# Attention and two mixtures on one core: waits of both mixtures and of the last unit reordered, low weights second in each group of three products

## The chip, the cores and the metric

One core of a Trainium2 chip (trn2) runs the whole program. The metric is the device time of one execution in microseconds. Five engines work from queues of their own and wait for each other on semaphores: TensorE (PE, and PEld for its weight loads), VectorE (DVE), ScalarE (ACT), GpSimd (POOL) and SyncE (SP), which only issues transfers here.

## The reference

Attention with softmax on queries and keys, then a first mixture (a product of two projections, `w3`, `w_out`), then four experts weighted by shares. All in float32:

```python
def _attn_ref(q, k, v):                      # (4, 8, 576, 64) each
    q_s = np.exp(q - q.max(-1, keepdims=True)); q_s /= q_s.sum(-1, keepdims=True) + 1e-09
    k_s = np.exp(k - k.max(2, keepdims=True)); k_s /= k_s.sum(2, keepdims=True) + 1e-09
    kv = np.einsum('bhsd,bhse->bhde', k_s, v)
    return np.einsum('bhsd,bhde->bhse', q_s, kv)
def _moe_ref(x, w1, w2, w3, w_out):          # x (2304, 512), d_ff 1024
    return (((x @ w1) * (x @ w2)) @ w3) @ w_out
def _moe2_ref(x, domain_probs, w1, w2):      # 4 experts, 512 -> 1024 -> 512
    p = domain_probs / (domain_probs.sum(-1, keepdims=True) + 1e-09)
    out = np.zeros((N, D))
    for e in range(E):
        out += p[:, e:e + 1] * (np.maximum(x @ w1[e], 0.0) @ w2[e])
    return out
```

## The kernel before

**Precision.** A float32 product is made of three matmuls in a rounded 4-byte format. Each operand is held as a high part and a low part (what the rounding left). `three` issues high x high, high x low and low x high into one PSUM bank. Each matmul loads its own 128x128 block of weights first.

**Tiling.** The 2304 tokens are three pairs of blocks (`pb` 0 to 2), each of 2 x 384 tokens. The inner products of both mixtures use a scheme of seven products in place of eight (A11, S2, A12, S1, S3, A22, S4): sums of quarters of the weights (`uf`, made by GpSimd) times sums of quarters of x (`xf`, the *forms* B11, B21, B22, T1 to T4). A product is 6 matmuls of 384 columns.

**First mixture.** 24 units; PE's slot n (`mix_slot` of the tensor block) is A11 of unit n, A22 and S4 of unit n-1, S2 and A12 of unit n, then `mix_out` of unit n-1 (8 tiles of 3 matmuls, over the three PSUM banks `O_BANK`), then S1 and S3 of unit n: 66 matmuls. VectorE's `mix_slot(n)` combines the products of unit n-1 in PSUM: `mix_c22` (L895), `gate` (L912), `a_second` (L935), `gate` again, `gate_lo` twice (L918), then `a_first(n)` (L927), which belongs to the next unit, then `mix_add(n - 1)` (L944): 8 additions, one for each tile of `mix_out`. Tile t of `mix_out` may start when the addition of tile t-3 has freed its bank.

**Between the mixtures.** The new x must be cut into forms again for each pair: a difference (`t_form`, L864 on DVE, L406 on POOL), a rounded copy on ScalarE (`form_hi`, L549) and the rest (`form_lo`, L874 on DVE, L398 on POOL). `t_form(4, T4)` is form T4 of pair 1 for the second mixture, (5, ...) of pair 2; (3, ...) of pair 0. These passes are written by hand between the slots. At the same time GpSimd makes the weights of the next group (`weight_form`, L378 and L380) and, for the experts' second weights, `u2_rows` (L412 and L415).

**Second mixture.** 48 units. PE's slot e is A11 of the next unit, A22 and S4 of unit e (`behind`), S2 of the next, `project(e)` (6 tiles of 6 matmuls of 512 columns), A12, S1, S3 of the next. DVE's `finish_c` makes C22, C21 and C12, `begin_c` C11, and `add_out` adds the six tiles to the output. Before S4, PE waits for `c22_part` (L895), and before A22 for ScalarE's snapshot of S3 (L552).

Nothing is scheduled by a planner: the order on each engine is the order of the code.

## Time and profile before

| | |
|---|---|
| median of 3 runs | 1135.0 us (1133.59 to 1135.19) |
| the profiled execution's own time | 1133.92 us |
| its span, first to last instruction | 1131.8 us, granted clock 1.000 |
| PE busy | 1116.3 us, 99% of the span, 6160 matmuls |
| DVE, ACT, POOL busy | 62%, 28%, 35% |
| chain that ended last | PE 93%, DVE 3%, everything else 1% or less each |

A matmul is pipelined: its row shows about 0.33 us for 384 columns, while the next one starts 0.17 us later. So a stall is read from the distance of two starts, and "idle" in a row is less than what is lost. All times are us from the start of the span.

### The profile page before, as it was taken

The page shows a single profiled execution, that of the slowest core. Times are in us where ns is not written, and L with a number is a line of the kernel's source. Part 1 is how long each engine was busy: PE and PEld are TensorE (multiplying, and loading weights), DVE is VectorE, ACT ScalarE, POOL GpSimd, SP SyncE. Part 2 cuts the span into 40 slices and gives each one's busy share as a digit, 9 for nine tenths or more (in the row PEclk, how much of TensorE's full clock was granted, in tenths as well). Part 3 has the DMA queues.
Part 4 walks back from the last instruction along what each step waited for, and adds up shares of the span by engine and source line. Part 5 has one row for each costly group of instructions (what it writes and reads, how often), then busy time and mean ns, then how long its engine had stood idle before and what let it go on. Part 6 is the DMA issues. An engine that isn't in the chain of part 4 may idle for free.

```text
span 1131.8 us, 16686 instructions
## 1 busy us (share of the span) xinstructions
PE 1116.3 (99%) x6160; PEld 1018.1 (90%) x6160; DVE 696.3 (62%) x1085; ACT 318.5 (28%) x641; POOL 393.7 (35%) x509
## 2 busy tenths in 40 slices
PE   8999999999999999999999999999999999999998
PEld 7877999999999989889999899998899998899997
DVE  6779667676678875555555555555555555555555
ACT  5788621212214331122221122211122211222211
POOL 1582332344353843324223132341323422224210
PEclk9999999999999999999999999999999999999999
DMA  7840000000000101001000010010100101001012
GB/s 291 315 159 1 20 10 10 19 20 19 19 20 1 56 1 38 20 19 37 19 19 21 16 37 19 19 37 0 37 19 19 37 0 37 19 19 37 1 56 112
DMA packets 12604, 46.76 MB, mean 41 GB/s; under 512 B 1552, under 2 KB 1552, under 8 KB 11536
## 3 DMA queue, kind: packets, MB, share of 16 engines
q1 hardware_dynamic: 12560, 46.18, 11.6%
q8 instruction: 27, 0.44, 0.2%
...
## 4 chain that ended last, share of the span: by engine, by line
PE 93%; DVE 3%; issue 1%; POOL 1%; ACT 1%; DMA 1%; SPq 0%; DVEq 0%; ACTq 0%
PE bank L1166 31%; PE bank L1167 30%; PE bank L1168 30%; PE bank L1210 1%; DVE whole L944 1%; PE bank L1236 1%; POOL qb L342 1%; DMA wout_raw<-in_moe_w_out 1%; PE bank L1223 1%; DVE qsum L831 0%; PE bank L1195 0%; DVE xf L874 0%; DVE xf_raw L864 0%; DVE acc L1000 0%; POOL qb L349 0%
## 5 line engine op out<-in xcount | busy, mean ns | idle before, releaser
L1166 PE MATMUL bank<-xf,uf 128*128 128x384 f32 x966 | 324.4, 336 | 5.8 <-issue 2.2
L1168 PE MATMUL bank<-xf,uf 128*128 128x384 f32 x966 | 323.4, 335 | 0.0
L1167 PE MATMUL bank<-xf,uf 128*128 128x384 f32 x966 | 323.1, 334 | 0.0
L1002 DVE SCALAR_TENSOR_TENSOR acc<-bank,pg,acc 128x512 f32<-128x512 f32 x270 | 202.7, 751 | 169.5 <-PE bank L1168 169.4
L603 ACT ACTIVATE hT<-bank 128x384 fp32r<-128x384 f32 x192 | 94.2, 490 | 508.1 <-DVE bank L974 439.0
L1168 PE MATMUL bank<-u,hT 128*128 128x512 f32 x576 | 225.0, 391 | 0.0
L1167 PE MATMUL bank<-u,hT 128*128 128x512 f32 x576 | 224.9, 391 | 0.0
L1166 PE MATMUL bank<-u,hT 128*128 128x512 f32 x576 | 224.2, 389 | 0.2 <-issue 0.2
L1166 PEld LDWEIGHTS bank<-xf,uf 128*128 128x128 f32 x966 | 181.3, 188 | 11.1 <-issue 5.9
L1167 PEld LDWEIGHTS bank<-xf,uf 128*128 128x128 f32 x966 | 181.4, 188 | 1.8
L1168 PEld LDWEIGHTS bank<-xf,uf 128*128 128x128 f32 x966 | 181.3, 188 | 0.0
L552 ACT ACTIVATE snap<-bank 128x384 f32<-128x384 f32 x216 | 105.9, 491 | 227.4 <-PE bank L1168 227.4
L962 DVE SCALAR_TENSOR_TENSOR hT<-bank,hT 128x384 fp32r<-128x384 f32 x192 | 107.1, 558 | 99.0 <-ACT hT L603 94.4
L378 POOL TENSOR_SCALAR uf<-stage 128x256 fp32r<-128x256 f32 x69 | 29.5, 428 | 386.0 <-PE bank L1168 385.9
L1168 PEld LDWEIGHTS bank<-u,hT 128*128 128x128 f32 x576 | 108.1, 188 | 22.6
L1166 PEld LDWEIGHTS bank<-u,hT 128*128 128x128 f32 x576 | 108.2, 188 | 22.3 <-issue 0.5
L1167 PEld LDWEIGHTS bank<-u,hT 128*128 128x128 f32 x576 | 108.1, 188 | 21.6
L895 DVE TENSOR_TENSOR bank<-bank,snap 128x384 f32<-128x384 f32 x72 | 40.8, 566 | 79.3 <-ACT snap L552 76.8
L944 DVE TENSOR_TENSOR whole<-bank,whole 128x384 f32<-128x384 f32 x168 | 85.7, 554 | 0.2 <-PE bank L1168 0.2
L380 POOL TENSOR_TENSOR uf<-sums,uf 128x256 fp32r<-128x256 f32 x92 | 68.0, 740 | 7.7
L378 POOL TENSOR_SCALAR uf<-sums 128x256 fp32r<-128x256 f32 x92 | 38.3, 416 | 58.2 <-PE bank L1168 58.2
L1166 PE MATMUL bank<-g,wf 128*128 128x384 f32 x168 | 58.1, 346 | 0.0
...
## 6 DMA issues: line engine op xcount, KB each, us to landing
...
```

The source lines that it names most:

```text
L342: nc.gpsimd.tensor_tensor(raw, raw, qmax[i % 2][:].unsqueeze(2).broadcast_to((P, TT * H, D)), ALU.subtract).then_inc(q_shifted, 1)
L378: nc.gpsimd.tensor_scalar(to[:, form, HI], of, 1.0, 0.0, ALU.mult, ALU.add).then_inc(pool_hi, 1)
L380: nc.gpsimd.tensor_tensor(to[:, form, LO], of, to[:, form, HI].bitcast(F32), ALU.subtract).then_inc(form_ready[form], 1)
L552: nc.scalar.activation(snap[:, i, :], ps[:, 0:TB], ACT.Copy).then_inc(snapped[i], 1)
L603: nc.scalar.activation(hT[:, HI, j, th, :], ps[:, 0:TB], ACT.Relu).then_inc(hi_done[blk], 1)
L895: nc.vector.tensor_tensor(W_BANK[:, 0:TB], Z_BANK[:, 0:TB], snap[:, 2, :], ALU.add).then_inc(c22_ready, 1)
L944: nc.vector.tensor_tensor(to, O_BANK[(MIX_TILES * n + t) % TT][:, 0:TB], to, ALU.add).then_inc(mix_added, 1)
L962: nc.vector.scalar_tensor_tensor(hT[:, LO, j, th, :], ps[:, 0:TB], 0.0, hT[:, HI, j, th, :].bitcast(F32), ALU.max, ALU.subtract).then_inc( ...
L1002: nc.vector.scalar_tensor_tensor(acc[:, tile, :], O_BANK[t % TT], scale, acc[:, tile, :], ALU.mult, ALU.add).then_inc(acc_added, 1)
L1166: nc.tensor.matmul(ps, w_hi_, x_hi_, start=start, stop=False, skip_group_check=onto)
L1167: nc.tensor.matmul(ps, w_hi_, x_lo_, start=False, stop=False, skip_group_check=onto)
L1168: return nc.tensor.matmul(ps, w_lo_, x_hi_, start=False, stop=stop, skip_group_check=onto)
```

## The change

1. `three` issues high x high, **low x high**, high x low: the block of low weights is second.
2. In the first mixture VectorE makes the 8 additions of unit n-1 ahead of `a_first(n)`.
3. In the last slot of the first mixture VectorE does `mix_c22(NM - 1)` ahead of `t_form(4, T4)`.
4. In the first two units of the second mixture `form_hi(4, T4)` moves on ScalarE behind the first snapshots and two forms of pair 2; on VectorE the output tiles are taken singly, and `form_lo(5, T2)` goes behind `form_lo(4, T4)`.
5. The last two units of the second mixture are written out (`last_slots`): three tiles of the projection of unit NE-1 are held back to lie between the products of unit NE (S3, A12, S1 and A22 of unit NE come ahead of them, S4 behind them).

```diff
@@ ScalarE
             relu_c11(0)
-            form_hi(4, T4)
             slot_begin(1, 1)
             form_hi(5, B11)
             form_hi(5, B21)
+            form_hi(4, T4)
             form_hi(5, T1)
...
-            slot_begin(NE, 0, ahead=False)
+            slot_begin(NE - 1, 1)
+            act.wait_ge(prod[S3], NM + NE)
+            snapshot(2, X_BANK[1])
+            relu_c11(NE - 1)
...
@@ VectorE
-            def mix_slot(n, ahead=True):
-
-                mix_c22(n - 1)
+            def mix_slot(n, ahead=True, added=False):
+
+                if not added:
+                    mix_c22(n - 1)
...
+                if n > NPB:
+                    mix_add(n - 1)
                 if ahead:
                     a_first(n)
-                if n > NPB:
-                    mix_add(n - 1)
...
             t_form(4, T2)
+            mix_c22(NM - 1)
             t_form(4, T4)
-            mix_slot(NM, ahead=False)
+            mix_slot(NM, ahead=False, added=True)
...
             t_form(5, T1)
-            add_out(1, 0, 0, True, 0, 2)
+            add_out(1, 0, 0, True, 0, 3)
             form_lo(4, T3)
-            add_out(1, 0, 0, True, 2, 3)
+            add_out(1, 0, 0, True, 3, 4)
             t_form(5, T2)
-            add_out(1, 0, 0, True, 3, 4)
+            add_out(1, 0, 0, True, 4, 5)
             t_form(5, T4)
-            add_out(1, 0, 0, True, 4, 6)
-            form_lo(5, T2)
+            add_out(1, 0, 0, True, 5, 6)
             begin_c(1)
             form_lo(4, T4)
+            form_lo(5, T2)
...
+            finish_c(NE - 1, 1)
+            add_out(NE - 1, NPB - 2, NG // 2 - 1, False, 0, TT)
+            begin_c(NE - 1)
+            c22_part(NM + NE)
+            relu_lo(C21, 1, 0, X_BANK[1], NE)
+            add_out(NE - 1, NPB - 2, NG // 2 - 1, False, TT)
+            relu_lo(C22, 1, 1, W_BANK, NE)
+            dve.wait_ge(snapped[1], NM + NE)
+            c12_part(NM + NE)
+            relu_lo(C12, 0, 1, Z_BANK, NE)
+            add_out(NE, NPB - 1, NG // 2 - 1, False)
...
@@ TensorE
                 nc.tensor.matmul(ps, w_hi_, x_hi_, start=start, stop=False, skip_group_check=onto)
-                nc.tensor.matmul(ps, w_hi_, x_lo_, start=False, stop=False, skip_group_check=onto)
-                return nc.tensor.matmul(ps, w_lo_, x_hi_, start=False, stop=stop, skip_group_check=onto)
+                nc.tensor.matmul(ps, w_lo_, x_hi_, start=False, stop=False, skip_group_check=onto)
+                return nc.tensor.matmul(ps, w_hi_, x_lo_, start=False, stop=stop, skip_group_check=onto)
...
+            def last_slots():
...
+                behind(n, gi, pb - 1, X_BANK[0])
...
+                product(uf, S2, T2, pb, now, False)
+                project(e, 0, TT)
...
+                product(uf, S3, T3, pb, now, False)
...
+                product(uf, A12, B21, pb, Y_BANK, True)
...
+                product(uf, S1, T1, pb, Z_BANK, True)
+                operands(gi, pb, A22, T4)
+                pe.wait_ge(snapped[2], n + 1)
+                product(uf, A22, T4, pb, now, False)
+                project(e, TT)
...
+                product(uf, S4, B22, pb, Z_BANK, False)
+                project(NE)
```

VectorE's queue in one slot of the first mixture, before (an ordinary slot):

```order
L895 TENSOR_TENSOR bank<-bank,snap 128x384
L912 TENSOR_TENSOR bank<-bank,a_sb 128x384
L935 TENSOR_TENSOR a_sb<-bank,snap 128x384
L912 TENSOR_TENSOR bank<-bank,a_sb 128x384
L918 TENSOR_TENSOR g<-bank,g 128x384 x2
L927 TENSOR_TENSOR a_sb<-bank,snap 128x384
L944 TENSOR_TENSOR whole_56<-bank,whole_56 128x384 x8
```

and the same slot of the change, whose lines of code have moved (L903 is L895, L920 L912, L943 L935, L926 L918, L952 the additions L944, L935 now `a_first`):

```order
L903 TENSOR_TENSOR bank<-bank,snap 128x384
L920 TENSOR_TENSOR bank<-bank,a_sb 128x384
L943 TENSOR_TENSOR a_sb<-bank,snap 128x384
L920 TENSOR_TENSOR bank<-bank,a_sb 128x384
L926 TENSOR_TENSOR g<-bank,g 128x384 x2
L952 TENSOR_TENSOR whole_56<-bank,whole_56 128x384 x8
L935 TENSOR_TENSOR a_sb<-bank,snap 128x384
```

Only the last two rows have changed places.

VectorE's queue from the additions of slot 23 to those of slot 24, before (L864 are `t_form(4, T1)`, then T2 and T4):

```order
L927 TENSOR_TENSOR a_sb<-bank,snap 128x384
L944 TENSOR_TENSOR whole_57<-bank,whole_57 128x384 x8
L864 TENSOR_TENSOR xf_raw_53<-whole_56 128x768
L864 TENSOR_TENSOR xf_raw_53<-whole_56,xf_raw_53 128x768 x2
L895 TENSOR_TENSOR bank<-bank,snap 128x384
L912 TENSOR_TENSOR bank<-bank,a_sb 128x384
```

and of the change (L872 is L864):

```order
L952 TENSOR_TENSOR whole_57<-bank,whole_57 128x384 x8
L935 TENSOR_TENSOR a_sb<-bank,snap 128x384
L872 TENSOR_TENSOR xf_raw_53<-whole_56 128x768
L872 TENSOR_TENSOR xf_raw_53<-whole_56,xf_raw_53 128x768
L903 TENSOR_TENSOR bank<-bank,snap 128x384
L872 TENSOR_TENSOR xf_raw_53<-whole_56,xf_raw_53 128x768
L920 TENSOR_TENSOR bank<-bank,a_sb 128x384
```

`mix_c22` stands ahead of the third difference, and that difference now stands ahead of the gate.

VectorE's queue in the last unit, before (L974 is `c11_part`, L895 C22, L968 C12, L962 `relu_lo`, L1002 the output tiles):

```order
L974 TENSOR_TENSOR bank<-bank,snap 128x384
L962 SCALAR_TENSOR_TENSOR hT<-bank,hT 128x384
L895 TENSOR_TENSOR bank<-bank,snap 128x384
L962 SCALAR_TENSOR_TENSOR hT<-bank,hT 128x384 x2
L968 TENSOR_TENSOR bank<-bank,snap 128x384
L962 SCALAR_TENSOR_TENSOR hT<-bank,hT 128x384
L1002 SCALAR_TENSOR_TENSOR acc<-bank,pg,acc 128x512 x6
```

and of the change, from the first three held tiles on:

```order
L1011 SCALAR_TENSOR_TENSOR acc<-bank,pg,acc 128x512 x3
L983 TENSOR_TENSOR bank<-bank,snap 128x384
L971 SCALAR_TENSOR_TENSOR hT<-bank,hT 128x384
L903 TENSOR_TENSOR bank<-bank,snap 128x384
L971 SCALAR_TENSOR_TENSOR hT<-bank,hT 128x384
L1011 SCALAR_TENSOR_TENSOR acc<-bank,pg,acc 128x512 x3
L971 SCALAR_TENSOR_TENSOR hT<-bank,hT 128x384
L977 TENSOR_TENSOR bank<-bank,snap 128x384
```

C11, C22 and C21 of the last unit now lie between the two halves of the output tiles of unit NE-1.

## Rows read from the trace of the kernel before

**Rows 1.** The page: busy time, and costliest groups (busy, mean ns of one | idle before)

```profile
PE 1116.3 (99%) x6160; PEld 1018.1 (90%) x6160; DVE 696.3 (62%) x1085; ACT 318.5 (28%) x641; POOL 393.7 (35%) x509
...
L380 POOL TENSOR_TENSOR uf<-sums,uf 128x256 fp32r<-128x256 f32 x92 | 68.0, 740 | 7.7
L378 POOL TENSOR_SCALAR uf<-sums 128x256 fp32r<-128x256 f32 x92 | 38.3, 416 | 58.2 <-PE bank L1168 58.2
```

**Rows 2.** Chain that ended last, its shares by line

```profile
by line: PE bank L1166 30.5%; PE bank L1167 30.0%; PE bank L1168 30.0%; issue 1.2%; PE bank L1210 0.7%; DVE whole L944 0.6%; PE bank L1236 0.6%; POOL qb L342 0.6%; DMA wout_raw<-in_moe_w_out 0.6%; PE bank L1223 0.5%; DVE qsum L831 0.5%; PE 
```

**Rows 3.** Waits of PE's weight loads, 140 to 420 (us in total, times, longest)

```profile
PEld bank L1166 <- DVE whole L944: 3.9, 19, 0.3
...
PEld bank L1166 <- DVE acc L1000: 0.4, 1, 0.4
```

**Rows 4.** Timeline of PE, an ordinary slot: start, us, line, operation

```profile
262.19 0.33 PE L1166 MATMUL bank<-g,wf 128*128 128x384 f32 x1
...
263.80 0.45 PE L1166 MATMUL bank<-g,wf 128*128 128x384 f32 x1
264.08 0.34 PE L1167 MATMUL bank<-g,wf 128*128 128x384 f32 x1
...
273.80 0.33 PE L1166 MATMUL bank<-g,wf 128*128 128x384 f32 x1
```

**Rows 5.** Timeline of DVE, the same slot

```profile
262.73 0.55 DVE L927 TENSOR_TENSOR a_sb<-bank,snap 128x384 f32<-128x384 f32 x1
263.20 4.08 DVE L944 TENSOR_TENSOR whole<-bank,whole 128x384 f32<-128x384 f32 x8
```

**Rows 6.** Timeline of PE and DVE, slot 24, where `a_first` is absent

```profile
378.97 0.33 PE L1166 MATMUL bank<-g,wf_last 128*128 128x384 f32 x1
...
379.76 4.16 DVE L944 TENSOR_TENSOR whole<-bank,whole 128x384 f32<-128x384 f32 x8 [0.17 <-PE bank L1168]
```

**Rows 7.** Timeline of DVE, slots 22 and 23, the passes behind the additions

```profile
360.13 2.69 DVE L874 TENSOR_TENSOR xf<-xf_raw,xf 128x768 fp32r<-128x768 f32 x3
...
371.75 0.95 DVE L864 TENSOR_TENSOR xf_raw<-whole 128x768 f32<-128x768 f32 x1
372.84 2.37 DVE L864 TENSOR_TENSOR xf_raw<-whole,xf_raw 128x768 f32<-128x768 f32 x2
375.13 0.55 DVE L895 TENSOR_TENSOR bank<-bank,snap 128x384 f32<-128x384 f32 x1
```

**Rows 8.** Timeline of POOL beside them

```profile
365.79 1.86 POOL L398 TENSOR_TENSOR xf<-whole,xf 128x768 fp32r<-128x768 f32 x1 [9.85 <-ACT xf L549]
...
371.80 1.18 POOL L378 TENSOR_SCALAR uf<-stage 128x256 fp32r<-128x256 f32 x1
373.06 1.34 POOL L380 TENSOR_TENSOR uf<-stage,uf 128x256 fp32r<-128x256 f32 x1
374.35 2.55 POOL L398 TENSOR_TENSOR xf<-whole,xf 128x768 fp32r<-128x768 f32 x1
```

**Rows 9.** Timeline of PE: `mix_out` of slot 23, and its S4 after a wait

```profile
366.74 0.33 PE L1166 MATMUL bank<-g,wf 128*128 128x384 f32 x1
...
375.74 0.45 PE L1166 MATMUL bank<-xf,uf_last 128*128 128x384 f32 x1 [0.33 <-DVE bank L895]
```

**Rows 10.** Timeline of DVE and POOL, first unit of the second mixture

```profile
386.31 0.95 DVE L874 TENSOR_TENSOR xf<-xf_raw,xf 128x768 fp32r<-128x768 f32 x1
...
386.36 3.17 POOL L415 TENSOR_TENSOR u<-u_first,u 128x1024 fp32r<-128x1024 f32 x1
```

**Rows 11.** Timeline of PE: the waits of units 1 and 2, and of the last unit

```profile
386.96 0.44 PE L1166 MATMUL bank<-xf,uf 128*128 128x384 f32 x1 [0.52 <-ACT snap L552]
...
404.23 0.45 PE L1166 MATMUL bank<-xf,uf 128*128 128x384 f32 x1 [1.20 <-DVE xf L874]
...
1117.62 0.41 PE L1166 MATMUL bank<-xf,uf 128*128 128x384 f32 x1 [0.67 <-ACT snap L552]
...
1120.12 0.47 PE L1166 MATMUL bank<-u,hT 128*128 128x512 f32 x1 [0.18 <-issue]
```

More of the change, by code:

```diff
@@ L607, in relu_c11, with slot_begin @@
                 relu_hi(C11, 0, 0, Y_BANK)
-            def slot_begin(e, par, ahead=True):
+            def slot_begin(e, par):
                 n = e + NM
@@ L613, in slot_begin @@
                 snapshot(2, X_BANK[1 - par])
-                if ahead:
-                    act.wait_ge(prod[A11], n + 1)
-                    snapshot(0, X_BANK[par])
+                act.wait_ge(prod[A11], n + 1)
+                snapshot(0, X_BANK[par])
                 act.wait_ge(c22_ready, n)
@@ L622, in slot_begin @@
                 relu_hi(C12, 0, 1, Z_BANK)
-                if ahead:
-                    act.wait_ge(prod[S2], n + 1)
-                    snapshot(1, X_BANK[par])
+                act.wait_ge(prod[S2], n + 1)
+                snapshot(1, X_BANK[par])
             def slot(e, par):
@@ L786, in _ @@
                     slot(gp * (2 * NPB) + s, s % 2)
-            for s in range(1, 2 * NPB):
+            for s in range(1, 2 * NPB - 1):
                 slot(NE - 2 * NPB + s, s % 2)
-            slot_begin(NE, 0, ahead=False)
+            slot_begin(NE - 1, 1)
+            act.wait_ge(prod[S3], NM + NE)
+            snapshot(2, X_BANK[1])
+            relu_c11(NE - 1)
+            act.wait_ge(prod[A22], NM + NE)
+            relu_hi(C21, 1, 0, X_BANK[1])
+            act.wait_ge(c22_ready, NM + NE)
+            act.wait_ge(out_ready, (NE - 1) * PAIR_TILES)
+            relu_hi(C22, 1, 1, W_BANK)
+            act.wait_ge(c12_ready, NM + NE)
+            relu_hi(C12, 0, 1, Z_BANK)
         @block.vector
@@ L1154, in _ @@
                     begin_c(e)
-            for s in range(1, 2 * NPB + 1):
+            for s in range(1, 2 * NPB - 1):
                 e = NE - 2 * NPB + s
@@ L1158, in _ @@
                 add_out(e, (s - 1) % NPB, NG // 2 - 1, False)
-                if s < 2 * NPB:
-                    begin_c(e)
+                begin_c(e)
+            finish_c(NE - 1, 1)
[9 more added lines that the diff above has]
+            add_out(NE, NPB - 1, NG // 2 - 1, False)
         @block.tensor
@@ L1345, in operands, with project @@
                 pe.wait_ge(f_ready[pb][of], 2)
-            def project(e):
-                for t in range(PAIR_TILES):
+            def project(e, t0=0, t1=PAIR_TILES):
+                for t in range(t0, t1):
                     th, col = t // TT, (t % TT) * P
@@ L1386, in slot @@
                 project(e)
-                if ahead:
-                    operands(gi, pb, A12, B21)
-                    product(uf, A12, B21, pb, Y_BANK, True)
-                    operands(gi, pb, S1, T1)
-                    product(uf, S1, T1, pb, Z_BANK, True)
-                    operands(gi, pb, S3, T3)
-                    pe.wait_ge(snapped[1], n + 1)
-                    product(uf, S3, T3, pb, now, False)
+                operands(gi, pb, A12, B21)
+                product(uf, A12, B21, pb, Y_BANK, True)
+                operands(gi, pb, S1, T1)
+                product(uf, S1, T1, pb, Z_BANK, True)
+                operands(gi, pb, S3, T3)
+                pe.wait_ge(snapped[1], n + 1)
+                product(uf, S3, T3, pb, now, False)
+            def last_slots():
+                n, e, gi, pb, now = NM + NE - 1, NE - 1, NG - 1, NPB - 1, X_BANK[1]
+                operands(gi, pb, A11, B11)
+                product(uf, A11, B11, pb, now, True)
+                behind(n, gi, pb - 1, X_BANK[0])
+                operands(gi, pb, S2, T2)
+                pe.wait_ge(snapped[0], n + 1)
+                product(uf, S2, T2, pb, now, False)
+                project(e, 0, TT)
+                operands(gi, pb, S3, T3)
+                pe.wait_ge(snapped[1], n + 1)
+                product(uf, S3, T3, pb, now, False)
+                operands(gi, pb, A12, B21)
+                product(uf, A12, B21, pb, Y_BANK, True)
+                pe.wait_ge(lo_done[C12], e)
+                operands(gi, pb, S1, T1)
+                product(uf, S1, T1, pb, Z_BANK, True)
+                operands(gi, pb, A22, T4)
+                pe.wait_ge(snapped[2], n + 1)
+                product(uf, A22, T4, pb, now, False)
+                project(e, TT)
+                operands(gi, pb, S4, B22)
+                pe.wait_ge(c22_ready, n + 1)
+                product(uf, S4, B22, pb, Z_BANK, False)
+                project(NE)
             pe.wait_ge(warm_zeroed, 1)
@@ L1507, in _ @@
                     slot(gp * (2 * NPB) + s, gp * 2 + s // NPB, s % NPB, s % 2)
-            for s in range(1, 2 * NPB):
+            for s in range(1, 2 * NPB - 1):
                 slot(NE - 2 * NPB + s, NG - 2 + s // NPB, s % NPB, s % 2)
-            slot(NE, NG, 0, 0, ahead=False)
+            last_slots()
 _INS = ["q", "k", "v", "moe_w12", "moe_w3t", "moe_w_out", "probs", "exp_w1", "exp_w2"]
```

13 lines of the change are left out of this document (5 added, 8 removed).

## The prediction

> **What bounds the kernel now.** I read the page first: TensorE is busy for 1116.3 of 1131.8 us [rows 1], and the chain that ended last is almost only its three matmul lines [rows 2]. No matmul is added or taken away, so the change can give only what TensorE loses in waits. Those don't show as idle time of matmuls, whose rows are longer than their distance; so I read the waits of the weight loads, and there is a pattern: 19 waits for L944, the additions of the first mixture [rows 3]. Then the timelines of the places with a wait: an ordinary slot [rows 4, 5], slots 22 to 24 and the passes between the mixtures [rows 6 to 10], and the last unit [rows 11].
>
> What a wait costs. In an ordinary slot `mix_out` starts at 262.19 and the next one at 273.80, 66 matmuls later; the second matmul of tile 3 starts at 264.08, ten matmuls after the first [rows 4]. From the two, (11.61 - 1.89) / 56 = 0.1736 us a matmul (I use 0.1733) and 1.89 - 10 x 0.1733 = 0.155 us lost. The wait ends at 263.80 and the second matmul follows 0.28 later instead of 0.17 [rows 4]: each restart costs 0.11 beyond the wait itself. So TensorE loses nothing if it is released 0.11 before the time at which it would start. The release follows the end of VectorE's work by 0.05 (263.20 + 0.55 against 263.80 [rows 4, 5]). From one group's start I count "M" = start of `mix_out` in slot n, M(n).
>
> **Additions ahead of `a_first`.** Now `a_first` is issued at M + 0.54, the first addition at M + 1.01 [rows 4, 5], and tile 3, due at M + 1.56, waits. Slot 24 has no `a_first`, and there the first addition starts at 379.76 = M + 0.79, as soon as tile 0 is there (idle 0.17 for TensorE); the eight take 4.16 at TensorE's pace [rows 6]. That is the changed order, already in the trace: release of tile 3 at 0.79 + 0.55 + 0.05 = M + 1.39, against 1.56 - 0.11 = 1.45. It clears by 0.06 only, and each later tile by the same, so a remainder is possible: bounds 0 (nothing cleared) and 0.155 a slot. I take 0.15. Slots 22 and 23 I cost apart; 17 slots are left: 17 x 0.15 = **2.5 us gained**. `a_first` now ends near M + 5.4; its next users (`gate`, the next A12) come after M + 8, so it is hidden there.
>
> **Slot 22.** What stands behind the additions is now late. The next pass was issued after `a_first` and eight unpaced additions; now at 0.79 + 4.16 - 0.55 + 0.47 = M + 4.87 comes `a_first`, and at M + 5.34 the first pass (0.47 from issue to issue [rows 5]). Before it was M + 1.01 + 4.08 - 0.08 = M + 5.01. The three `form_lo` (0.87 apart [rows 7]) put `mix_c22` at M + 7.94, done 8.50, release 8.55. S4 is due after 48 matmuls, M + 8.35 with 0.03 of roughness: loss 8.55 + 0.28 - 8.52 = 0.31. The addition wait saved here is the largest of the nineteen (0.3 in rows 3; 0.24 by starts). **-0.1 us.**
>
> **Slot 23, and the shared port.** Here rows 7 and 8 show how VectorE and GpSimd pass each other. A difference takes 0.95 alone; the pair from 372.84 takes 2.37, because L380, alone 0.74, stands in between: it takes 1.34 and ends at 374.40, and the VectorE pass that was issued before that ends at 375.21, 0.81 later [rows 1, 7, 8]. L398, alone 1.86, takes 2.55 and ends 1.69 after the VectorE pass. So one waits for the other entirely; whoever comes first, goes first.
>
> The Trainium skill says the same ("SBUF — State Buffer", section "Who interferes with whom"): a VectorE instruction with two SBUF inputs contends with a GpSimd instruction that reads SBUF, and the second to issue blocks fully. It speaks against this change; without it the sum would be the first rival's below. By that rule, the trace agrees (2.37 against 2 x 0.95).
>
> The relative order changes. Without blocks GpSimd would issue its first L378 at 371.80 and L380 0.49 later (0.416 + 0.08 [rows 1, 8]), that is M(23) + 5.55 with M(23) = 366.74 [rows 9]; `t_form(4, T1)` stands at M + 5.01 and wins. In the change T1 moves to M + 5.34, and GpSimd, released by ScalarE ahead of S4 (22), is 0.31 earlier against M(23): L380 at M + 5.24. It wins by 0.1. Then T1 ends at 5.98 + 0.81 = 6.79; L398 goes ahead of T2 and ends at 6.79 + 1.69 = 8.48; T2 ends at 9.29; `mix_c22` is issued 0.08 before that (375.13 against 375.21 [rows 7]), done 9.77, release 9.82. S4 starts effectively at 9.93, where now it does so at 375.74 + 0.11 = M + 9.11 [rows 9]. The move of `mix_c22` ahead of T4 would have brought it to 8.35 otherwise. T4 now stands ahead of the gate, behind or ahead of another L380 (0.04 between them): the gate is issued at 10.6 to 11.1, and `gate_lo` two passes later lets `mix_out` start at M + 13.05 (18 matmuls after S4) to 13.35; now it is 378.97 - 366.74 = 12.23 [rows 6, 9]. **-0.8 to -1.1 us.**
>
> **First unit of the second mixture.** Now `form_lo(4, T1)` is issued at 386.31 and GpSimd's L415 at 386.36, 0.05 behind [rows 10]; L415 alone is 3.17 less the 0.81 it was held, 2.4. In the change GpSimd's queue, up to the transfer it waits for, ends 0.1 to 0.3 earlier against M(23), while M(24) is 0.8 to 1.1 later: L415 comes at M(24) + 6.0 to 6.9, VectorE's pass at M + 7.34 or later. L415 wins and ends at 9.0 to 9.3; the pass ends 0.81 later, `c22_part` 0.48 after that: release M + 10.3 to 10.6, S4 effectively at 10.4 to 10.7. Now: A22 at 386.96 [rows 11] + 0.11 + six matmuls = M + 9.14. The wait for the snapshot (0.52 idle, 0.8 by starts) goes, since `form_hi(4, T4)` no longer stands ahead of it, but the wait for C22 takes its place. With slot 23 the two ends meet: 13.05 + 10.7 = 13.35 + 10.4 = 23.75, against 12.23 + 9.14 = 21.37: **-2.4 us** for both.
>
> **Units 1 and 2.** PE idles 1.20 for `form_lo(4, T4)` [rows 11]: by starts 1.20 + 0.33 - 0.17 = 1.36, with the restart 1.48. A wait for an output tile (0.4 at the loads [rows 3], 0.25 by starts) goes too, since the third tile is taken earlier. T4's pass comes 0.87 earlier by `form_lo(5, T2)` and 0.67 by one output tile that is taken into idle time. 1.54 earlier on VectorE, 0.25 earlier wanted: my count leaves 0.3 of a wait at A22, and as `form_lo(5, T2)` is now ahead of C22, another 0.3 at S4. 1.48 + 0.25 - 0.6 = **1.1 gained**; bounds 0.5 and 1.7.
>
> **Last unit.** Idle 0.67 before A22 and 0.18 before `project(NE)` [rows 11]; by starts 0.84 + 0.34, and 0.16 for the two restarts: 1.34. In the written order S3's snapshot has A12 and S1 beside it (2.1 us against 0.5 + 0.5), C21 and C11 have three tiles and S4 (5 us), C12 three tiles (4.1 us against some 2.3). All clear by a microsecond or more. One more change between 384 and 512 columns, up to 0.07. **1.3 gained.** The last addition and transfer stay as they are.
>
> **Low weights second.** Before, the second load of a group repeats the block of the first, the third doesn't; now none repeats. The chain gives the repeated one (L1167) and the changed one (L1168) 30.0% each [rows 2], equal within 0.1% or 1.1 us over all groups. Price 0, bounds -1.1 and +1.1. The waits of a group all stand ahead of its first matmul, so the order moves no wait.
>
> **Sum.** 2.5 - 0.1 - 2.4 + 1.1 + 1.3 = 2.4: from the profiled execution's 1133.9 to 1131.5 us. The median of the runs shown, 1135.0, lies 1.1 above that execution, so **1132.6 us**.
>
> **The rivals.**
> *The port doesn't decide.* If T1 stays ahead of L380, or GpSimd runs later than I count, slot 23 gives its 0.5 + 0.11 at S4 and 0.1 of the additions (+0.7), and unit 1 some 0.2. Sum 2.5 - 0.1 + 0.7 + 0.2 + 1.1 + 1.3 = 5.7: 1129.3 us. For it: my order at T1 hangs on 0.1 us, and every term is a measured wait. Against: even if T1 wins, T4 meets L398 and L415 is ahead of `form_lo(4, T1)`. 0.3.
> *The additions don't clear.* 0.06 us of margin is not there, TensorE still stops at each tile; term one is 0 and the sum -0.1: 1135.0 us. Against it: in slot 24 the eight additions took 4.16, the time of 24 matmuls, with that order [rows 6]. 0.1.
> *Slower by the order of weights.* If a repeated block is cheaper to load and the chain's shares hide it: a matmul of 384 columns costs 13 ns above 160 ns (384 at 2.4 GHz, clock 1.000). A quarter of that, 3.3 ns, over at most 2,053 groups is 6.8: 1139.3 us. It cancels the gain from 1.2 ns a group on and is slower by over 0.2% from 2.3 ns. Against: rows 2. 0.05.
>
> **How the numbers follow.** The forecast has 0.55, its own range 1131.6 to 1133.6. To hold 8 in 10 the range goes down over the first rival and stops short of the second and third: 1128.9 to 1134.8. 0.2% is 2.27 us, about what a measurement of this kernel tells from no change, and the forecast lies just beyond it: of its 0.55 I give 0.32 to faster and 0.23 to same. Faster 0.32 + 0.30 = 0.62, same 0.23 + 0.10 = 0.33, slower 0.05.
>
> **What would show it.** Ordinary slots 11.44 apart instead of 11.60, and no weight load waiting for the additions. The first addition at M + 0.79. In slot 23 L380 or L398 longer than alone and `t_form(4, T1)` over 1.3; `mix_c22` near M + 9.2 and TensorE losing about 1.6 there. L415 at its bare 2.4, the `form_lo` beside it long, TensorE waiting for C22 in unit 1 near 2 us. No wait in the last two units. 384-column matmuls still 0.173 apart. The prediction is wrong if `t_form(4, T1)` is at 0.95 and `mix_c22` near M + 7.6 (then the first rival), or if the pitch moves.

## The result and the profile after

The changed kernel takes 1133.13 us (median of 20 runs, 1131.03 to 1135.46); the kernel before, run beside it 20 times, 1134.97 us (1133.3 to 1136.49). The ratio is 0.9983, with a 95% interval of 0.9976 to 0.999: 1.84 us less. The interval leaves out 1, but the step is under the 0.2% (2.27 us) by which the prediction parts faster from same. The forecast was 1132.6 us. Two executions of the whole record, one of x_fill at 4460 us and one of the kernel before at 1226 us, were in a slow state and are left out of every comparison.

The changed kernel's runs fall into groups by the mean clock that TensorE was granted, and this matters for all that follows, because the steps between the groups are as large as the change:

| mean granted clock | runs of the changed kernel | range | median |
|---|---|---|---|
| 1.000 | 6 | 1131.03 to 1131.54 | 1131.45 |
| 0.998 | 9 | 1132.41 to 1133.33 | 1133.15 |
| 0.997 | 5 | 1134.70 to 1135.46 | 1134.88 |

Of before's 20 runs 8 lie between 1133.3 and 1133.8 and 12 between 1134.9 and 1136.5, and none in between. Their clocks are not listed, but those of before's later runs beside the experiments are: at 1.000 their medians were 1133.2 to 1133.8, at 0.998 1134.7 to 1135.2. So the 8 (median 1133.58) are taken as the runs at full clock, and like for like the change gives 2.1 us. Before's own median at 1.000 differs by up to 0.6 us from one set of runs to another, so where an experiment below is set against the change's 1131.45 or 1133.13, which come from another set, half a microsecond is not a difference. The profiled execution of the changed kernel (1133.33 us, span 1131.3) is one of those at 0.998. The windows view shows where (PE, PEld, DVE, ACT, POOL busy and instructions, then PEclk, the share of full clock):

```profile
88.00:92.00 4.00, 3.66 (x81) 3.05 (x77) 3.87 (x4) 3.66 (x8) 3.84 (x3) 1.00 0.01 4
92.00:94.00 2.00, 0.12 (x1) 0.15 (x2) 2.00 (x3) 1.85 (x3) 0.09 (x1) 1.00 0.00 0
94.00:96.00 2.00, 2.00 (x22) 1.46 (x22) 2.00 (x4) 0.00 (x0) 0.00 (x0) 0.87 0.00 0
96.00:98.00 2.00, 2.00 (x12) 1.72 (x6) 2.00 (x3) 1.56 (x4) 0.00 (x0) 0.50 0.00 0
98.00:100.00 2.00, 2.00 (x22) 1.19 (x22) 2.00 (x4) 0.42 (x1) 0.00 (x0) 0.77 0.00 0
```

TensorE idles for 2.22 us and starts again at 93.88, long ahead of all that edits 2 to 5 touch; some 1.5 us after that start it runs for some 3 us at half clock (0.50, 1.2 GHz). The records after it stand 1.5 us later against before's (0.26 ahead at 94, 1.26 behind at 100). So I compare distances between marks and not times from the start.

The page, which answers to [rows 1]: TensorE's matmuls are as before; VectorE has 4.2 us more and the weight loads 4.6.

```profile
PE 1116.1 (99%) x6160; PEld 1022.7 (90%) x6160; DVE 700.5 (62%) x1085; ACT 318.2 (28%) x641; POOL 393.2 (35%) x509
```

Waits of the weight loads from 140 to 420, against [rows 3] (L1186 is before's L1166, L952 the additions, L903 `c22_part`):

```profile
PEld bank L1186 <- issue: 2.8, 2, 2.4
PEld bank L1186 <- DVE bank L903: 2.0, 2, 1.7
PEld bank L1186 <- DVE whole L952: 0.3, 1, 0.3
```

Nineteen waits for the additions have become one. In their place stand two waits for C22 (in slots 23 and 22), and two that this view puts down to "issue": the 2.4 is the wait for C22 in unit 1, the 0.4 the one at S4 of unit 2. An ordinary slot, PE and DVE, against [rows 4, 5] (L935 is `a_first`):

```profile
262.12 0.33 PE L1186 MATMUL bank<-g,wf 128*128 128x384 f32 x1
...
263.69 0.34 PE L1186 MATMUL bank<-g,wf 128*128 128x384 f32 x1
...
273.58 0.33 PE L1186 MATMUL bank<-g,wf 128*128 128x384 f32 x1
```

```profile
262.91 4.14 DVE L952 TENSOR_TENSOR whole<-bank,whole 128x384 f32<-128x384 f32 x8 [0.16 <-PE bank L1188]
266.97 0.55 DVE L935 TENSOR_TENSOR a_sb<-bank,snap 128x384 f32<-128x384 f32 x1
```

The first addition comes at M + 0.79, tile 3 at M + 1.57 without a wait, and the next slot after 11.46 us (11.61 before). Slot 23 on VectorE and GpSimd, against [rows 7, 8] (L872 are the differences of `t_form`):

```profile
371.48 1.48 DVE L872 TENSOR_TENSOR xf_raw<-whole 128x768 f32<-128x768 f32 x1
373.09 2.38 DVE L872 TENSOR_TENSOR xf_raw<-whole,xf_raw 128x768 f32<-128x768 f32 x1
375.40 0.55 DVE L903 TENSOR_TENSOR bank<-bank,snap 128x384 f32<-128x384 f32 x1
375.86 1.50 DVE L872 TENSOR_TENSOR xf_raw<-whole,xf_raw 128x768 f32<-128x768 f32 x1
```

```profile
371.41 0.74 POOL L380 TENSOR_TENSOR uf<-stage,uf 128x256 fp32r<-128x256 f32 x1
372.10 2.55 POOL L398 TENSOR_TENSOR xf<-whole,xf 128x768 fp32r<-128x768 f32 x1
374.63 1.11 POOL L378 TENSOR_SCALAR uf<-sums 128x256 fp32r<-128x256 f32 x1
```

L380 is issued 0.07 ahead of T1 and keeps its 0.74; T1 takes 1.48 instead of 0.95 and ends 0.81 after it. L398 is next in line and is held for T1; T2 is held for L398. What TensorE sees of it, S4 of slot 23 and of unit 1:

```profile
376.00 0.44 PE L1186 MATMUL bank<-xf,uf_last 128*128 128x384 f32 x1 [1.34 <-DVE bank L903]
...
390.16 0.41 PE L1186 MATMUL bank<-xf,uf 128*128 128x384 f32 x1 [2.06 <-DVE bank L903]
```

And ahead of the second one, in unit 1, DVE and POOL, against [rows 10] (L882 is `form_lo(4, T1)`):

```profile
386.85 2.69 DVE L882 TENSOR_TENSOR xf<-xf_raw,xf 128x768 fp32r<-128x768 f32 x1
389.46 0.55 DVE L903 TENSOR_TENSOR bank<-bank,snap 128x384 f32<-128x384 f32 x1
```

```profile
386.34 2.38 POOL L415 TENSOR_TENSOR u<-u_first,u 128x1024 fp32r<-128x1024 f32 x1
```

In unit 2 A22 starts without a wait (404.71), and S4, six matmuls later, waits (406.08):

```profile
404.71 0.37 PE L1186 MATMUL bank<-xf,uf 128*128 128x384 f32 x1
...
406.08 0.41 PE L1186 MATMUL bank<-xf,uf 128*128 128x384 f32 x1
```

In the last unit, A22, S4 and `project(NE)` follow one another without a gap where 0.67 and 0.18 idle stood in [rows 11]: the last matmuls of S4 and the first of `project(NE)` (lines between are left out).

```profile
1119.13 0.35 PE L1186 MATMUL bank<-xf,uf 128*128 128x384 f32 x1
...
1119.32 0.34 PE L1187 MATMUL bank<-xf,uf 128*128 128x384 f32 x1
...
1119.68 0.39 PE L1186 MATMUL bank<-u,hT 128*128 128x512 f32 x1
```

### The profile page after: what moved, and what is told of

Its sections match the earlier page's. It is cut to its first block, busy times and chain, and to the rows that moved or that the text cites. A ratio compares the mean times of both kernels' runs of the same rounds, so it can differ in the third digit from the quotient of the medians.

```text
span 1131.3 us, 16689 instructions
## 1 busy us (share of the span) xinstructions
PE 1116.1 (99%) x6160; PEld 1022.7 (90%) x6160; DVE 700.5 (62%) x1085; ACT 318.2 (28%) x641; POOL 393.2 (35%) x509
## 4 chain that ended last, share of the span: by engine, by line
PE 93%; DVE 3%; POOL 1%; issue 1%; ACT 1%; DMA 0%; SPq 0%; DVEq 0%; ACTq 0%
PE bank L1186 31%; PE bank L1188 30%; PE bank L1187 30%; PE bank L1230 1%; DVE whole L952 1%; PE bank L1256 1%; POOL qb L342 1%; PE bank L1243 1%; DVE qsum L839 0%; DMA wout_raw<-in_moe_w_out 0%; PE bank L1215 0%; DVE xf L882 0%; DVE xf_raw L872 0%; POOL qb L349 0%; DVE kneg L817 0%
## 5 line engine op out<-in xcount | busy, mean ns | idle before, releaser
L1186 PE MATMUL bank<-xf,uf 128*128 128x384 f32 x966 | 324.9, 336 | 5.6 <-issue 2.2
L1186 PE MATMUL bank<-u,hT 128*128 128x512 f32 x576 | 224.0, 389 | 0.0
L1186 PEld LDWEIGHTS bank<-xf,uf 128*128 128x128 f32 x966 | 181.6, 188 | 11.4 <-issue 7.9
L378 POOL TENSOR_SCALAR uf<-stage 128x256 fp32r<-128x256 f32 x69 | 28.6, 415 | 387.5 <-PE bank L1188 387.4
L1186 PEld LDWEIGHTS bank<-u,hT 128*128 128x128 f32 x576 | 108.2, 188 | 21.4
L952 DVE TENSOR_TENSOR whole<-bank,whole 128x384 f32<-128x384 f32 x168 | 87.1, 556 | 3.9 <-PE bank L1188 3.9
L903 DVE TENSOR_TENSOR bank<-bank,snap 128x384 f32<-128x384 f32 x72 | 40.7, 565 | 72.2 <-ACT snap L552 69.7
L380 POOL TENSOR_TENSOR uf<-sums,uf 128x256 fp32r<-128x256 f32 x92 | 67.8, 736 | 7.7
L378 POOL TENSOR_SCALAR uf<-sums 128x256 fp32r<-128x256 f32 x92 | 39.5, 429 | 57.7 <-PE bank L1188 57.7
L1186 PE MATMUL bank<-g,wf 128*128 128x384 f32 x168 | 56.4, 336 | 0.0
```

Of the source, the lines that this page charges most:

```text
L378: nc.gpsimd.tensor_scalar(to[:, form, HI], of, 1.0, 0.0, ALU.mult, ALU.add).then_inc(pool_hi, 1)
L380: nc.gpsimd.tensor_tensor(to[:, form, LO], of, to[:, form, HI].bitcast(F32), ALU.subtract).then_inc(form_ready[form], 1)
L903: nc.vector.tensor_tensor(W_BANK[:, 0:TB], Z_BANK[:, 0:TB], snap[:, 2, :], ALU.add).then_inc(c22_ready, 1)
L952: nc.vector.tensor_tensor(to, O_BANK[(MIX_TILES * n + t) % TT][:, 0:TB], to, ALU.add).then_inc(mix_added, 1)
L1186: nc.tensor.matmul(ps, w_hi_, x_hi_, start=start, stop=False, skip_group_check=onto)
```

## The experiments

Ratios are to the kernel before, run beside each. "At 1.000" means the runs with that mean clock. The theory is that of the prediction: VectorE and GpSimd hold each other off in slot 23 and in unit 1, and that decides what the change is worth. The rivals are that VectorE is only late by its own queue, and that the order of weights costs.

### Edit 1 alone: low weights second (e_weights)

```diff
-                nc.tensor.matmul(ps, w_hi_, x_lo_, start=False, stop=False, skip_group_check=onto)
-                return nc.tensor.matmul(ps, w_lo_, x_hi_, start=False, stop=stop, skip_group_check=onto)
+                nc.tensor.matmul(ps, w_lo_, x_hi_, start=False, stop=False, skip_group_check=onto)
+                return nc.tensor.matmul(ps, w_hi_, x_lo_, start=False, stop=stop, skip_group_check=onto)
```

> The kernel before with edit 1 alone: low weights second. My forecast: no change, 384-column matmuls 0.1733 apart and 512-column ones 0.2267, all waits as before, time within 0.3 us of before. Rival (a repeated weight block is cheaper to load): slower by 3 us or more, with a wider pitch.

Measured: 1133.77 us, ratio 0.9999 (0.999 to 1.0008). At 1.000 the three runs have 1133.48, before's 1133.21. The order of weights costs nothing that this interval shows, and the 384-column matmuls stay 0.174 us apart; that rival, which had 3 us or more, is gone.

Its profiled execution was by accident more telling: 1138.16 us, the slowest of its eleven. VectorE, GpSimd and TensorE in unit 1, with VectorE's and GpSimd's program of before:

```profile
387.39 3.15 DVE L874 TENSOR_TENSOR xf<-xf_raw,xf 128x768 fp32r<-128x768 f32 x1
```

```profile
387.36 2.37 POOL L415 TENSOR_TENSOR u<-u_first,u 128x1024 fp32r<-128x1024 f32 x1
```

```profile
391.17 0.66 PE L1166 MATMUL bank<-xf,uf 128*128 128x384 f32 x1 [1.80 <-DVE bank L895]
391.62 0.52 PE L1167 MATMUL bank<-xf,uf 128*128 128x384 f32 x1
```

In before's profile VectorE's pass was issued 0.05 ahead of L415 and took 0.95 [rows 10]; here it is 0.03 behind and takes 3.15. Two executions of the same order of passes, two outcomes 2 us apart. What moves is GpSimd's side: its L412 waits for the transfer of `u_first`, and starts at M(24) + 6.25 in before's profile, + 6.17 here and + 7.14 in that of e_fill_before, while VectorE's pass is issued at M(24) + 7.34, 7.34 and 7.32. In e_fill_before it meets L412 instead of L415 and takes 1.67. The first and the last of the three:

```profile
385.22 1.05 POOL L412 TENSOR_SCALAR u<-u_first 128x1024 fp32r<-128x1024 f32 x1 [3.53 <-DMA u_first<-in_exp_w]
```

```profile
385.93 1.04 POOL L412 TENSOR_SCALAR u<-u_first 128x1024 fp32r<-128x1024 f32 x1 [4.45 <-DMA u_first<-in_exp_w]
```

Behind the wait of e_weights TensorE's rows are 0.52 long and 0.32 apart: the clock fell too.

### Edit 2 alone: additions ahead of `a_first` (e_adds)

```diff
+                if n > NPB:
+                    mix_add(n - 1)
                 if ahead:
                     a_first(n)
-                if n > NPB:
-                    mix_add(n - 1)
```

> The kernel before with edit 2 alone: the eight additions ahead of a_first. By the port theory (the one of the prediction: VectorE and GpSimd block each other) the ordinary slots give 17 x 0.13 = 2.2 us, slot 22 costs 0.4, in slot 23 t_form(4, T1) is issued at M + 5.3 behind L380 and takes 1.4 to 1.5, and mix_c22, still behind T4, comes near M + 10.1, so that M(23) to M(24) is 14.0 to 14.3 instead of 12.2 (-1.9), and in the first unit of the second mixture L415 is ahead of form_lo(4, T1) (-1.3): in sum 1.4 us SLOWER than before, edit 2 alone doesn't pay. By the rival (the port doesn't decide, VectorE's queue is only reordered) slot 23 is 12.3 to 12.6 and unit 1 unchanged: 1.5 to 1.8 us faster.

Measured: 1137.15 us, ratio 1.0021 (1.0012 to 1.003): slower, 2.7 us by the medians, and 1.05 in the runs at 0.998 (1135.79 against 1134.74). From M(3) to M(22) it gains 2.55 us (217.73 against 220.28). VectorE and TensorE in slot 23:

```profile
371.03 1.48 DVE L864 TENSOR_TENSOR xf_raw<-whole 128x768 f32<-128x768 f32 x1
372.64 3.47 DVE L864 TENSOR_TENSOR xf_raw<-whole,xf_raw 128x768 f32<-128x768 f32 x2
376.03 0.56 DVE L895 TENSOR_TENSOR bank<-bank,snap 128x384 f32<-128x384 f32 x1
```

```profile
376.64 0.44 PE L1166 MATMUL bank<-xf,uf_last 128*128 128x384 f32 x1 [2.43 <-DVE bank L895]
...
378.68 0.52 PE L1166 MATMUL bank<-xf,uf 128*128 128x384 f32 x1
379.00 0.52 PE L1167 MATMUL bank<-xf,uf 128*128 128x384 f32 x1
```

`mix_c22` is issued at M + 10.3. M(23) to M(24) is 15.75, of which 1.5 are ten matmuls at half clock behind the wait: 14.25, as the port theory has it. Unit 1 loses 0.93 (12.17 against 11.24) instead of 1.3. The rival, which had a gain, falls: what edit 2 gives in the ordinary slots it loses at two places where VectorE's passes now come behind GpSimd's. The clock takes more: 9 of 11 runs were at 0.997, against none of the 33 of before beside it. The profile, one of the nine, has two falls, at 95 and here, where a profile at 0.998 has one.

### Edit 3 undone (e_noc22)

```diff
-            mix_c22(NM - 1)
             t_form(4, T4)
-            mix_slot(NM, ahead=False, added=True)
+            mix_slot(NM, ahead=False)
```

> The changed kernel with edit 3 undone: mix_c22 stands behind t_form(4, T4) again. By the port theory T4 is held too (the three differences of edit 2 alone took 1.48 and 3.47), so M(23) to M(24) is 14.2 to 14.3 instead of 13.24, that is 1.0 us lost; but GpSimd's L415 then starts about 1.0 earlier against M(24), the blocked form_lo(4, T1) ends 0.7 to 0.8 earlier against it, and the wait for C22 in unit 1 shrinks by as much. Sum 0.2 to 0.3 us slower than the change, unless the longer wait of 2.7 us brings a fall of TensorE's clock (1.5 us more). By the rival (no such coupling, mix_c22 is simply one pass later) slot 23 loses 0.9 and unit 1 keeps its 2.3: 0.9 us slower.

Measured: 1133.56 us, ratio 0.9998 (0.9989 to 1.0007); the change's was 0.9983. M(23) to M(24) is 15.72, with 1.56 of it from half clock: 14.16. Unit 1 gives 0.76 back (12.15 from M(24) to `project(1)`, 12.91 with the change). The coupling is as the theory has it: of the 0.9 that edit 3 gives in slot 23, some 0.8 is lost again in unit 1. Whether edit 3 is worth more than that by the clock is not shown: with S4's wait at 2.7 us instead of 1.6 none of the 11 runs was at 1.000 (7 at 0.998, 4 at 0.997), against 6 of 20 of the changed kernel, but at like clock the two kernels agree (1133.31 and 1133.15 at 0.998, 1134.82 and 1134.88 at 0.997), and the intervals of the two ratios meet. What the profile does show is a fall at this wait and none at 92. The first row of S4 and the next, 0.49 apart where 0.28 is usual:

```profile
375.51 0.69 PE L1185 MATMUL bank<-xf,uf_last 128*128 128x384 f32 x1 [2.42 <-DVE bank L903]
376.00 0.52 PE L1186 MATMUL bank<-xf,uf_last 128*128 128x384 f32 x1
```

### Edit 4 alone: units 1 and 2 (e_units)

```diff
             relu_c11(0)
-            form_hi(4, T4)
             slot_begin(1, 1)
             form_hi(5, B11)
             form_hi(5, B21)
+            form_hi(4, T4)
...
             begin_c(1)
             form_lo(4, T4)
+            form_lo(5, T2)
```

with the output tiles taken singly, as in the diff of the change.

> The kernel before with edit 4 alone: form_hi(4, T4) later on ScalarE, output tiles taken singly, form_lo(5, T2) behind form_lo(4, T4). My count: the wait of 1.2 us for T4 in unit 2 shrinks to 0.3 to 0.4 (1.1 to 1.3 gained) and the snapshot wait of 0.5 (0.8 by starts) in unit 1 goes, but VectorE's c22 there ends near M(24) + 8.7, so S4 starts near M + 9.0 where it started at 9.14: 0.1 to 0.2 more. Sum 1.2 to 1.5 us faster. Rival (another operand is late in unit 2 at the same place): under 0.5 us.

Measured: 1134.11 us, ratio 0.9997 (0.9988 to 1.0006); 0.7 less at 1.000 (1132.53 against 1133.21) and 0.5 at 0.998. By marks M(24) to `project(1)` is 11.08 (11.24 before) and `project(1)` to `project(2)` 16.24 (17.25): 1.17 gained. S4 of unit 1, then A22 and S4 of unit 2:

```profile
388.14 0.41 PE L1166 MATMUL bank<-xf,uf 128*128 128x384 f32 x1 [0.31 <-DVE bank L895]
...
402.94 0.44 PE L1166 MATMUL bank<-xf,uf 128*128 128x384 f32 x1
...
404.38 0.41 PE L1166 MATMUL bank<-xf,uf 128*128 128x384 f32 x1
```

By starts unit 2 waits 0.26 + 0.11 and 0.29: the 0.3 and 0.3 of my count, where in the changed kernel only one came. The marks agree with the lower end of the expectation; that the totals show less is within what three and eight runs can tell.

### Edit 5 alone: the last two units (e_tail)

```diff
-            slot(NE, NG, 0, 0, ahead=False)
+            last_slots()
```

with its parts on VectorE and ScalarE, as in the diff of the change.

> The kernel before with edit 5 alone: the last two units written out. My count: both waits of the last unit (0.84 and 0.34 by starts and 0.16 for restarts) go, 1.2 to 1.3 us faster, everything before unit NE-1 unchanged. Rival (a wait for C12 or for an output tile takes their place): under 0.5 us.

Measured: 1133.37 us, ratio 0.9994 (0.9985 to 1.0003); at 0.998, where 10 of 11 runs lie, 1133.38 against 1134.74, 1.36 less. `project(NE - 1)` to `project(NE)` is 13.50 instead of 14.68. No wait takes the place of the two.

### One more wait on GpSimd (x_hold23)

```diff
             t_form(4, T3)
+            pool.wait_ge(c22_ready, NM)
             weight_form(KF, A12)
```

> The changed kernel with one more wait on GpSimd: the form A12 of the next weights is made only after mix_c22(NM - 1). VectorE's program is untouched. By the port theory t_form(4, T1) and T2 take their bare 0.95, S4 of slot 23 has no wait (it lost 1.6), and M(23) to M(24) is 11.6 to 11.8. GpSimd's queue then ends 1.5 to 2 us later, and with it the transfer of u_first, so the new wait is u2_ready ahead of project(1), near 390.4 by the clock of the changed kernel's trace, against 392.3: sum 1.6 to 1.9 us faster than the change. By the rival (VectorE is simply late behind the additions and a_first) S4 keeps a wait of 1.5 or more and the time stays or gets worse.

Measured: 1131.13 us, ratio 0.9969 (0.9959 to 0.9978); at 1.000 1129.73, 1.7 below the change. VectorE, whose program is untouched:

```profile
371.24 0.95 DVE L873 TENSOR_TENSOR xf_raw<-whole 128x768 f32<-128x768 f32 x1
372.32 0.96 DVE L873 TENSOR_TENSOR xf_raw<-whole,xf_raw 128x768 f32<-128x768 f32 x1
373.19 0.56 DVE L904 TENSOR_TENSOR bank<-bank,snap 128x384 f32<-128x384 f32 x1
```

Both differences take their bare time, S4 has no wait, M(23) to M(24) is 11.46. A wait added to one engine makes the kernel faster; a VectorE that is late by its own queue could not do that. The rival falls. Then the new wait, at the counted place and 0.7 us earlier than counted; M(24) to `project(1)` is 12.32 with it:

```profile
389.70 0.49 PE L1187 MATMUL bank<-u,hT 128*128 128x512 f32 x1 [1.11 <-POOL u L415]
```

### GpSimd's pass moved, then VectorE's too (x_b21, x_b21_t1)

```diff
             weight_form(KF, A12)
-            form_lo(4, B21)
             for form in (S1, S3, A22, S4):
                 weight_form(KF, form)
+            form_lo(4, B21)
```

> The changed kernel with GpSimd's form_lo(4, B21) (1.85 us, of which nothing is needed before unit 1) moved behind the weight forms into the 3.5 us in which GpSimd waits for u_first. By the port theory t_form(4, T1) is still held by L380 (1.4 to 1.5), T2 is not, mix_c22 is issued near M + 7.8, S4 waits 0.1 to 0.3 instead of 1.6; L415 comes 2 to 3 us earlier, ends near M(24) + 8, and form_lo(4, T1) behind it near M + 8.8, so that the wait for C22 in unit 1 falls from 2.3 to 1.1 or 1.2: sum 2.3 to 2.6 us faster than the change. Rival (the length of VectorE's own queue decides): S4's wait stays above 1 us and the gain is under 1 us.

Measured: 1131.55 us, ratio 0.9974 (0.9965 to 0.9983); at 1.000 1130.25, 1.2 below the change and not 2.3 to 2.6. Slot 23 came as expected (M(23) to M(24) 11.67, S4 waits 0.1). Unit 1 didn't: L415 starts at 384.71, M(24) + 6.8, because L412 ahead of it waits for the transfer of `u_first` and then meets a pass of VectorE (1.74 instead of 1.05). `form_lo(4, T1)` is behind it again (2.69), and TensorE waits at S4 as long as before:

```profile
388.53 0.41 PE L1186 MATMUL bank<-xf,uf 128*128 128x384 f32 x1 [2.07 <-DVE bank L903]
```

The mechanism held, my time for L415 was 1.2 us too early. With `form_lo(4, T1)` behind `c12_part`:

```diff
             begin_c(0)
-            form_lo(4, T1)
             dve.wait_ge(pchain, 4)
-            finish_c(1, 1)
+            finish_c(1, 1, between=lambda: form_lo(4, T1))
```

> As the last, and in the first unit form_lo(4, T1) on VectorE stands behind c12_part instead of ahead of c22_part (its reader on TensorE comes 9 us later). By the port theory neither c22_part nor anything ahead of it meets L415: no wait for C22 in unit 1, M(24) to project(1) 10.4 to 10.6 instead of 12.9: sum 3.4 to 3.7 us faster than the change, and faster than both kernels. Rival: another operand (C21, or u2_ready) is late at the same place and takes the gain back.

Measured: 1129.76 us, ratio 0.996 (0.9946 to 0.9973); at 1.000 (two runs) 1128.67, 2.8 below the change and not 3.4 to 3.7. C22 is no longer waited for, but A22 is 0.75 late for ScalarE's snapshot (M(24) to `project(1)` 11.18, expected 10.4 to 10.6): `form_lo(4, T2)`, met by L412, took 1.63 and put off `c11_part`, which ScalarE's queue waits for ahead of the snapshot.

### TensorE's idle time filled (x_fill, e_fill_before)

```diff
+            pe.wait_ge(w_copied, KF)
+            for _ in range(8):
+                nc.tensor.matmul(X_BANK[0][:, 0:P], warm[:], warm[:], start=True, stop=True)
             mix_a11(0)
```

> The changed kernel with eight 128x128 matmuls on a block of zeros ahead of the first product A11, in the 2.2 us in which TensorE idles at 92 us; their bank is overwritten by that product, nothing else changes. If the fall of the granted clock to 1.2 GHz that the changed kernel's trace shows from 95 to 99 us follows from that idle time, it comes in none of the runs, the slower runs at a mean clock of 0.998 (1132.4 to 1133.3) are gone, and most runs lie at 1131.0 to 1131.6, with at most the ones left in which the wait of 2.3 us for C22 in unit 1 does the same: median 1.4 to 1.8 us below the change's 1133.1. Rival (the fall comes by itself, as from the chip's load): the same mixture of clocks as before and no change of the median.

> The kernel before with the eight filling matmuls of x_fill. If the idle 2.2 us at 92 us is what the clock falls after, nearly all runs come at a mean clock of 1.000 and near 1133.3 us (the before of the runs so far: 26 of 74 runs or so at 1.000), but for those in which form_lo(4, T1) loses its race against GpSimd's L415 in unit 1 (0.03 to 0.05 us apart) and TensorE waits 2 us there. Rival (the fall comes by itself): the same share of slower runs as the kernel before beside it.

Measured: x_fill 1132.13 us, ratio 0.9976 (0.9966 to 0.9985), which is 1.0 below the change's median and not 1.4 to 1.8; 6 runs at 1.000, one at 0.999, 4 at 0.998 (1132.9 to 1133.1), none at 0.997. That is not clear of the change itself, since the intervals of the two ratios overlap. The kernel before with it: 1133.21 us, ratio 0.9987 (0.9977 to 0.9996), all 11 runs at 1.000, while of the 15 beside it 8 were below (of the 75 beside the earlier experiments 52 were). One of the 11, at 1135.41, and two of before's at 1.000, at 1135.44 and 1135.67, lie 2 us above the rest at full clock, as a lost race in unit 1 would put them; they were not profiled. The eight matmuls are 16 rows in the trace. The window in which the clock was 0.50, now in x_fill:

```profile
92.00:94.00 2.00, 1.76 (x16) 1.60 (x15) 2.00 (x4) 1.81 (x3) 0.05 (x1) 1.00 0.00 0
94.00:96.00 2.00, 2.00 (x23) 1.44 (x23) 2.00 (x4) 0.00 (x0) 0.00 (x0) 1.00 0.00 0
96.00:98.00 2.00, 2.00 (x23) 1.45 (x24) 2.00 (x3) 1.95 (x4) 0.00 (x0) 1.00 0.00 0
```

The rival falls by e_fill_before: eight useless matmuls in an idle stretch take 1.4 us off before's median and leave no run below 1.000. That the four x_fill runs at 0.998 come from its remaining wait of 2.25 us in unit 1 is an inference: its profile has that wait, but is one of those at 1.000.

### The versions that beat both (x_best, x_best2)

x_best is x_b21_t1 with the filling and four more passes moved; its core:

```diff
             form_lo(3, T3)
+            mix_c22(NM - 2)
             form_lo(3, T4)
-            mix_slot(NM - 1)
+            mix_slot(NM - 1, added=True)
...
-            form_lo(4, T2)
-            begin_c(0)
+            begin_c(0, lambda: form_lo(4, T2))
...
-            t_form(5, T4)
+            form_lo(4, T4)
             add_out(1, 0, 0, True, 5, 6)
-            begin_c(1)
-            form_lo(4, T4)
-            form_lo(5, T2)
-            finish_c(2, 0)
+            begin_c(1, lambda: t_form(5, T4))
+            finish_c(2, 0, after_c22=(5, T2))
```

> The changed kernel with form_lo(4, B21) moved on GpSimd and form_lo(4, T1) behind c12_part (as x_b21_t1), the filling matmuls of x_fill, and three more passes moved on VectorE: form_lo(4, T2) into the wait behind c11_part of unit 1 (the snapshot of S3 made A22 wait 0.75 there), form_lo(4, T4) ahead of t_form(5, T4) and form_lo(5, T2) behind c22_part in unit 2 (0.55 of waits), and mix_c22(NM - 2) ahead of form_lo(3, T4) in slot 22 (0.3). By the count of waits: x_b21_t1's 1128.7 in runs at full clock less 1.6, near 1127.1 us, and every run at a mean clock of 1.000 since no wait of 2 us is left: 6 to 7 us below before's median. Rival (the moved passes meet L412 or L415 at other places): 1128 to 1129 us.

Measured: 1127.8 us, ratio 0.9935 (0.9921 to 0.995), all 6 runs at 1.000. 0.7 above the count: `t_form(5, T1)` meets GpSimd's L398 and takes 2.46, and TensorE loses 0.87 at the fourth tile of `project(1)`. x_best2 puts that pass behind the first tile:

```diff
-            t_form(5, T1)
-            add_out(1, 0, 0, True, 0, 3)
+            add_out(1, 0, 0, True, 0, 1)
+            t_form(5, T1)
+            add_out(1, 0, 0, True, 1, 3)
```

> x_best with t_form(5, T1) behind the first output tile of unit 1 instead of ahead of it. In x_best's trace GpSimd's L398 of 1.85 us is issued 0.21 ahead of that difference, which takes 2.46 instead of 0.95 and holds the first tile's addition to 390.06, so that TensorE stops for 0.87 at the fourth tile. By the port theory the difference is still long, but only the second tile's addition is behind it, whose bank is wanted 1.4 us later: the stop of 0.87 goes, 0.8 us faster than x_best (near 1127.0 us). Rival (the adding itself is too slow there): the stop moves to the fifth tile and the time stays.

Measured: 1126.86 us, ratio 0.993 (0.9913 to 0.9946), all 5 runs at 1.000. The pass is still held, and nobody waits for what is behind it:

```profile
388.06 0.74 DVE L1015 TENSOR_SCALAR acc<-bank,pg 128x512 f32<-128x512 f32 x1
388.71 1.85 DVE L872 TENSOR_TENSOR xf_raw<-whole 128x768 f32<-128x768 f32 x1
390.49 1.40 DVE L1015 TENSOR_SCALAR acc<-bank,pg 128x512 f32<-128x512 f32 x2
```

## Why the prediction came out as it did

The forecast of 1132.6 us is 0.5 below the median, and its likeliest case is the one that came. It counted 2.4 against the profiled execution. At full clock the runs give 2.1, the medians 1.8 and the marks of the two profiles 1.7 (slot 23 is in the table by itself and again with unit 1, and counts once):

| step | predicted | in the profiles |
|---|---|---|
| ordinary slots | +2.5 | +2.25 (M(3) to M(22) 220.28, then 218.03) |
| slot 22 | -0.1 | -0.40 (11.71, then 12.11) |
| slot 23 | -0.8 to -1.1 | -1.01 (12.23, then 13.24) |
| slot 23 and unit 1 | -2.4 | -2.68 (unit 1: 11.24, then 12.91) |
| units 1 and 2 | +1.1 | +1.33 (17.25, then 15.92) |
| last unit | +1.3 | +1.18 (14.68, then 13.50) |
| order of weights | 0 | 0 |

**Additions.** Right: no tile waits for its addition from M(3) to M(21), and a slot gained 0.13 and not 0.15; the changed kernel's slots are 11.45 to 11.48 where 66 matmuls need 11.44.

**Slot 22.** Here the size was off. The wait at S4 was there as counted (0.19 + 0.11), but the additions didn't clear: the first one was issued at M + 1.14 instead of M + 0.79, and tile 3 waited 0.31. The same 0.31 stands in every kernel with edit 2, in x_best2 too, so it isn't chance. GpSimd's L398, which runs beside it until M + 0.91, isn't it: in slot 21 L398 runs until M + 0.95, and the addition comes at M + 0.79. What holds the addition stays open.

**Slot 23.** Right step by step. I had T1 come 0.1 us behind L380; it came 0.07 behind, took 1.48, and S4 lost 1.62 where I counted 1.57. x_hold23, in which GpSimd stands still and VectorE's passes take 0.95, shows that GpSimd's passes are the cause. The sentence that T1's order hangs on 0.1 us was also right, in a wider sense than I used it: such an order isn't a property of the kernel but of the execution.

**Unit 1.** The mechanism was right: L415 at its bare 2.4, `form_lo(4, T1)` long, TensorE waiting for C22. I counted 0.3 us too little for it and slot 23 together.

**Units 1 and 2.** S4 of unit 2 waits 0.28 + 0.08, as counted. The other 0.3, at A22, did not come in the changed kernel (404.71 follows 0.18 behind the matmul before it), but it did in e_units. So the term gave 1.33 and not 1.1.

**The last unit and the weights.** Right; the last unit gave 1.2 of the 1.3.

**What the sum left out.** The clock. I took before's profile, at 1.000, as the kernel's time and put 1.1 us on top to reach its median, without asking what the 1.1 were: for the most part runs in which TensorE's clock fell after an idle stretch (e_fill_before). I also priced a wait at its length and 0.11 for the restart; a wait above 2 us can cost 1.5 more. That this didn't spoil the total is in part luck. Both kernels had the idle stretch at 92, so the 1.1 us stood in both medians; but the changed kernel had swapped a race in unit 1 for a sure wait, and 5 of its 20 runs are at 0.997.

**The first rival** (the port doesn't decide, 5.7 less) is not even the kernel with that collision taken away in slot 23: x_hold23 is 3.4 below before by the medians and 3.5 at full clock. Slot 23 gives what the rival had for it (12.23, then 11.46), but the new wait makes unit 1 1.1 longer (11.24, then 12.32).
